# Attention in a fused attention and expert kernel: whole row tiles as pipeline steps, and keys and queries turned into the outputs' bank

**Trace summary.** How to read it: one execution, slowest core, us unless ns; L and a number is a source line. 1 busy time by engine, 2 the same in 40 slices (tenths; PEclk the granted TensorE clock), 3 DMA queues, 4 the chain that set the end, 5 groups by cost and what they waited for, 6 DMA issues and landing times.

```text
span 1105.8 us, 19594 instructions
## 1 busy us (share of the span) xinstructions
PE 1078.0 (97%) x5911; PEld 877.4 (79%) x5912; DVE 918.4 (83%) x1844; ACT 594.0 (54%) x1060; POOL 259.6 (23%) x191
## 2 busy tenths in 40 slices
PE   6999999899999999999999999999999999999997
PEld 4777777688888888888788888888888888888885
DVE  6788888769999999999859979869977986987975
ACT  6888888323232323232356756546655665655663
POOL 1022111255767666465200001002001002000101
PEclk9999999999999999999999999999999999999999
DMA  8999771289887879697330010010010002000000
GB/s 200 242 298 277 183 200 45 78 265 292 270 282 265 287 238 311 204 319 262 113 135 1 1 40 39 1 39 38 0 39 38 0 0 77 0 0 10 29 1 39
DMA packets 155755, 142.54 MB, mean 129 GB/s; under 512 B 106160, under 2 KB 122032, under 8 KB 154672
## 3 DMA queue, kind: packets, MB, share of 16 engines
q0 software_dynamic: 27584, 92.48, 24.2%
q1 hardware_dynamic: 127824, 49.19, 17.7%
q10 hardware_dynamic: 288, 0.13, 0.0%
HBM read 118.70 MB, written 23.32 MB: 128 GB/s over the span
## 4 chain that ended last, share of the span: by engine, by line
PE 70%; DVE 8%; ACT 1%; DMA 1%; issue 1%; POOL 0%; POOLq 0%; ACTq 0%; DVEq 0%
PE bank L1177 23%; PE bank L1179 23%; PE bank L1178 23%; DVE bank L1698 1%; DVE poly L1804 1%; DVE poly L1802 1%; PE bank L1249 1%; DVE poly L1817 1%; DVE gl L1826 1%; DVE quot_a L1796 0%; DVE quot_a L1820 0%; DVE quot_a L1811 0%; DVE w_lo L1772 0%; DMA routed_x<-xt,slot_now 0%; DVE quot_b L1820 0%
## 5 line engine op out<-in xcount | busy, mean ns | idle before, releaser
L1698 DVE STREAM_TRANSPOSE bank<-hbuf 32x256 f32<-32x256 f32 x464 | 211.5, 456 | 27.1 <-ACT hbuf L781 20.1
L499 POOL TENSOR_TENSOR w_lo<-stage,w_hi 128x2048 fp32r<-128x2048 f32 x32 | 147.6, 4613 | 68.7 <-DMA w_hi<-in_moe_w_dram 34.4
L1177 PE MATMUL bank<-w_hi,gh 128*128 128x512 f32 x384 | 150.5, 392 | 0.3 <-DVE gl L1826 0.3
L1177 PE MATMUL bank<-x2Th,w_hi 128*128 128x512 f32 x384 | 149.5, 389 | 0.5 <-DVE poly L1804 0.5
L1179 PE MATMUL bank<-w_hi,gl 128*128 128x512 f32 x384 | 149.5, 389 | 0.0
L1178 PE MATMUL bank<-w_lo,gh 128*128 128x512 f32 x384 | 149.5, 389 | 0.0
L1179 PE MATMUL bank<-x2Th,w_lo 128*128 128x512 f32 x384 | 149.4, 389 | 0.0
L635 POOL DMA_INDIRECT out_dram<-stage,ids x24 | 29.6, 1235 | 510.2 <-ACT stage L895 494.4
L1178 PE MATMUL bank<-x2Tl,w_hi 128*128 128x512 f32 x384 | 149.4, 389 | 0.0
L1177 PE MATMUL bank<-w_hi,xTh 128*128 (+1 forms) x240 | 93.4, 389 | 0.3 <-DVE xTl L1610 0.3
L1177 PE MATMUL bank<-w_hi,hTh 128*128 x240 | 93.5, 389 | 0.0
(11 more groups left out here) (228 smaller groups left out, 2219.3 us busy)
## 6 DMA issues: line engine op xcount, KB each, us to landing
w_hi<-in_moe_w_dram POOLq DMA_DIRECT2D x32, 1024.0 KB, 7.3
stage<-in_moe_w_dram POOLq DMA_DIRECT2D x32, 1024.0 KB, 8.5
routed_y<-ybuf SPq DMA_DIRECT2D x31, 256.0 KB, 3.9
xg<-routed_x SPq DMA_DIRECT2D x122, 64.0 KB, 4.6
x<-routed_y SPq DMA_DIRECT2D x6, 1056.0 KB, 5.1
kraw<-in_k_dram SPq DMA_DIRECT2D x24, 256.0 KB, 4.3
qraw<-in_q_dram SPq DMA_DIRECT2D x24, 256.0 KB, 4.6
vraw<-in_v_dram SPq DMA_DIRECT2D x24, 256.0 KB, 4.1
```

Source lines behind the costliest of these rows:

```text
L499: pool.tensor_tensor(w_lo[:, at:at + CH], stage[:, c % 2, :], w_hi[:, at:at + CH].bitcast(F32), ALU.subtract).then_inc(chunk_ready, 1)
L1177: pe.matmul(dst, lhs_hi, rhs_hi, start=first, stop=False)
L1698: ins = dve.transpose(HB_ps[q // 2][r * QD:(r + 1) * QD, :, q % 2 * QD:(q % 2 + 1) * QD], rows)
```

**Starting point.**

| what | value |
|---|---|
| time, median of three runs | 1106.95 us (1106.89 to 1107.42) |
| the profiled execution's own time | 1107.41 us |
| its span in the profile | 1105.8 us |
| PE (TensorE matmuls) busy | 1078.0 us, 97% |
| PEld (TensorE weight loads) busy | 877.4 us, 79% |
| DVE (VectorE) busy | 918.4 us, 83% |
| ACT (ScalarE) busy | 594.0 us, 54% |
| POOL (GpSimd) busy | 259.6 us, 23% |
| granted TensorE clock, mean | 0.998 |

**Task.**

```python
B, H, S, D = 4, 8, 768, 64            # batch, heads, sequence, head size
# n_global = 8, n_local = 96; all arrays float32
scores = q @ k.transpose(0, 1, 3, 2) / sqrt(D)
rel = pos[:, None] - pos[None, :]
keep = (pos[None, :] < n_global) | ((rel >= 0) & (rel < n_local))
scores = where(keep, scores + bias(head, distance), -1e9)
a = exp(scores - scores.max(-1))
x = (a / (a.sum(-1) + 1e-9)) @ v       # B, H, S, D -> 3072 rows of 512
x = experts(x)                         # argmax of x @ w_gate, relu(x @ w1[e]) @ w2[e]
out = g(x @ w_in) @ w_out              # g: a cubic over a quadratic
```

**Change tried.** A pipeline step becomes a whole row tile. TensorE makes all eight heads' scores together, turns keys, probabilities, queries, logits and outputs one after another, and then does all weighing products of the tile before. Keys and queries are turned into `O_ps` in place of `X_ps`; so the weighing waits until the queries have been copied out, and the key turn until the outputs have been. VectorE's list is ordered anew to match, its query copies go to ScalarE, and the subtraction of the low weight parts moves to GpSimd, in pairs of quarters between its stores of routed rows.

```diff
+            def turn_key(t):
+                b, i = divmod(t, QT)
+                pe.wait_ge(kq_in[i], 32 * (b + 1))
+                if t >= 3:
+                    pe.wait_ge(ot_sb, t - 2)
+                turn_into(O_ps, "k", b, i)
+
+            def turn_query(t):
+                if t > 0:
+                    pe.wait_ge(kt_sb, t + 1)
+                turn_into(O_ps if t > 0 else X_ps, "q", *divmod(t, QT))
...
             def weigh(u):
...
+                    if t + 2 < NT:
+                        pe.wait_ge(qt_sb, t + 3)
...
             def pe_steps():
-                for u in range(-2, NU + 9):
...
+                for t in STEPS:                      # range(-1, NT + 2)
+                    key, now, prev, row, pair = tile_at(t + 1), tile_at(t), tile_at(t - 1), tile_at(t - 2), rank_at(t)
+                    if now is not None:
+                        scores(2 * now)
+                        scores(2 * now + 1)
+                    if row is not None:
+                        logits_of(*divmod(row, QT))
...
+                    if key is not None:
+                        turn_key(key)
+                    if prev is not None:
+                        turn_probs(2 * prev)
+                    if key is not None:
+                        turn_query(key)
+                    if pair is not None:
+                        pe.wait_ge(lt_sb, row + 1)
+                        route_rank(*divmod(pair, QT // 2))
+                    if row is not None:
+                        turn_logits(*divmod(row, QT))
+                    if prev is not None:
+                        turn_probs(2 * prev + 1)
+                    if row is not None:
+                        turn_x(*divmod(row, QT), n=pair)
+                    if prev is not None:
+                        weigh(2 * prev)
+                        weigh(2 * prev + 1)
...
             def act_steps():
+                for t in STEPS:
+                    key, now, prev, row = tile_at(t + 1), tile_at(t), tile_at(t - 1), tile_at(t - 2)
                     if row is not None:
                         evac_o(*divmod(row, QT))
...
+                    if prev is not None:
+                        exps(2 * prev + 1, range(4))
+                    if t == 1:
+                        scale_window()
+                    if row is not None:
                         evac_logits(*divmod(row, QT))
                     if key is not None:
                         evac_k(*divmod(key, QT))
+                    if prev is not None:
+                        evac_pt(2 * prev)
+                    if now is not None:
+                        exps(2 * now, (0,))
+                    if key is not None:
+                        evac_q(*divmod(key, QT))
+                    if prev is not None:
+                        evac_pt(2 * prev + 1)
+                    if now is not None:
+                        exps(2 * now, (1, 2, 3))
+                    if key is not None and key % QT <= 1:
+                        copy_lead(*divmod(key, QT))
...
             def dve_steps():
+                for t in STEPS:
+                    now, prev, row, old = tile_at(t), tile_at(t - 1), tile_at(t - 2), tile_at(t - 3)
+                    placed, picked = rank_at(t), pick_at(t)
+                    if old is not None and old < LAST - 1:
+                        normalise(*divmod(old, QT))
+                    if now is not None:
+                        maxes(2 * now)
+                    if now == 0:
+                        maxes(1)
                         window_table()
                         scale_window()
+                    if prev is not None:
+                        invert(*divmod(prev, QT))
+                        evac_pt(2 * prev)
                     if row is not None:
                         weigh_logits(*divmod(row, QT))
                     if placed is not None:
                         read_ranks(*divmod(placed, QT // 2))
                     if row is not None:
                         sum_logits(*divmod(row, QT))
+                    if now is not None and now > 0:
+                        maxes(2 * now + 1, (0, 1))
+                    if prev is not None:
+                        evac_pt(2 * prev + 1)
+                    if now is not None and now > 0:
+                        maxes(2 * now + 1, (2, 3))
                     if placed is not None:
                         place_pair(*divmod(placed, QT // 2), placed % 2, 1 - placed % 2)
+                    if picked is not None:
                         pick(*divmod(picked, QT // 2), picked % 2)
-                    if low in LOW_AT:
-                        low_part(*divmod(LOW_AT.index(low), 4))
...
             def batch(b, first=False, last=False):      # GpSimd
...
-                    if (b, i) == (1, 4):
-                        next_part(3)
+                    if (b, i) in LOW_AT:
+                        c, n = LOW_AT[b, i]
+                        low_parts(c, (n, n + 1))
+                        if n == 2 and c < 2:
+                            next_part(c + 2)
```

More of the change, by code:

```diff
@@ L266, in later, with tile_at, rank_at, pick_at @@
             return not isinstance(b, int) or b > 0
[L268 to L279, removed]
-            for u in range(-2, NU + 9):
[L281 to L296, removed]
+        STEPS = range(-1, NT + 2)
+        def tile_at(t):
+            return t if 0 <= t < NT else None
+        def rank_at(t):
+            n = (t - 4) // 2
+            return n if t % 2 == 0 and 0 <= n < LAST // 2 else None
+        def pick_at(t):
+            n = (t - 3) // 2
+            return n if t % 2 == 1 and 0 <= n < LAST // 2 else None
         XREAD = {"k": kt_sb, "q": qt_sb, "g": lt_sb, "x": x_ready, "l": lg_read, "r": rank_read}
@@ L301, in build_program, with x_bank_free @@
             XORDER_FULL += [("q", i), ("g", i), ("x", i), ("l", i)] + ([("r", i // 2)] if i % 2 else [])
-        def x_bank_free(eng, kind, b, i, full=False):
-            if full and (kind, i) == ("k", 0):
+        def x_bank_free(eng, kind, b, i):
+            if (kind, i) == ("k", 0):
                 eng.wait_ge(rank_read, b * (QT // 2) + 1)
-            elif full:
+            else:
                 kk, ii = XORDER_FULL[XORDER_FULL.index((kind, i)) - 1]
                 eng.wait_ge(XREAD[kk], b * (QT // 2) + ii + 2 if kk == "r" else b * QT + ii + 1)
[L310 to L314, removed]
         @block.sync
@@ L556, in first_part, with low_parts @@
                 fetch(c, expert_src(0)[c], XK[c])
+            def low_parts(c, pieces):
+                pool.wait_ge(chunk_in[c % 2], 16 * (c // 2 + 1))
+                pool.wait_ge(hi_in[c], 16)
+                for n in pieces:
+                    at = c * CH + n * CH // 4
+                    ins = pool.tensor_tensor(w_lo[:, at:at + CH // 4], stage[:, c % 2, n * CH // 4:(n + 1) * CH // 4],
+                                             w_hi[:, at:at + CH // 4].bitcast(F32), ALU.subtract)
+                    if n == 3:
+                        ins.then_inc(chunk_ready, 1)
+            LOW_AT = {(1, 0): (0, 0), (1, 2): (0, 2), (1, 4): (1, 0), (2, 0): (1, 2), (2, 2): (2, 0), (2, 4): (2, 2), (3, 0): (3, 0),
+                      (3, 2): (3, 2)}
             def batch(b, first=False, last=False):
@@ L584, in _ @@
             batch(0, True)
-            next_part(2)
             for b in range(1, B - 1):
@@ L648, in evac_k @@
                 own = kslots[:, :, i * KS + GL:(i + 1) * KS]
-                act.activation(own, X_ps[:, :].rearrange("p (j n) -> p j n", j=H // 2), ACT.Copy).then_inc(kt_sb, 1)
+                act.activation(own, O_ps[:, :].rearrange("p (j n) -> p j n", j=H // 2), ACT.Copy).then_inc(kt_sb, 1)
             def copy_lead(b, i):
@@ L661, in evac_q @@
                 act.wait_ge(qt_ps, b * QT + i + 1)
-                src = X_ps if later(b) or i > 0 else PT_ps[1]
+                src = O_ps if later(b) or i > 0 else X_ps
                 act.activation(qT[:, i % 2, :, :], src[:, :].rearrange("p (j n) -> p j n", j=H // 2),
@@ L719, in normalise_last, with scale_window @@
                 mul.then_inc(x_ready, 1)
+            def scale_window():
+                act.wait_ge(dist_ready, 1)
+                for h in range(H // 2, H):
+                    mul = act.activation(bias[:, h, :], tmpw[:, 3, :], ACT.Copy, scale=slope(h))
+                mul.then_inc(bias_ready, 1)
             def act_steps():
-                for u in range(-2, NU + 9):
-                    key, query, row = tile_of(u + 2), tile_of(u + 1), tile_of(u - 5)
+                for t in STEPS:
+                    key, now, prev, row = tile_at(t + 1), tile_at(t), tile_at(t - 1), tile_at(t - 2)
                     if row is not None:
                         evac_o(*divmod(row, QT))
-                    if query is not None and u not in (1, 3) and not dve_query(query):
-                        evac_q(*divmod(query, QT))
                     if row == LAST:
@@ L730, in act_steps @@
```

(83 more changed lines are left out.)

**Estimate beforehand.** TensorE was taken to bound the attention stage at 8.1 us a tile; 0.8 less for shape changes plus 0.3 of waits gives 7.6, saving 11 us over 22 tiles, less 3: 1107 - 8 = 1099 us, between 1090 and 1111.

**After the run.** New time over old: 1.0074, so slower.

The changed kernel takes 1114.99 us (median of four runs, 1114.01 to 1116.85) against 1106.92 us before (also of four): a ratio of 1.0074 (95% interval 1.0057 to 1.0091), slower by about 8 us. The profiled execution took 1116.85 us, its span is 1115.3 us, 9.5 us longer than before, and the mean granted clock is 0.992 instead of 0.998.

A forecast was written before the change was run, and what follows sets the result against it.

The forecast's parts named there:

- The low parts leave VectorE, which isn't the limit.: Attention stage: subtracting low weight parts leaves VectorE, busy 96.9 of 120 us and not the limit; no cost was charged.
- The gain of the order alone: Attention stage: whole-tile steps take about 7.6 us a tile, 0.5 less, over some 22 tiles 11 us.
- 3 us at the start and the end: Attention's start and end: 3 us charged, as the last four exponentials, 2 us, wait with no next scores to fill TensorE.
- waits on ScalarE: Attention steps: TensorE waits for ScalarE's key copy and another copy before the next probability turns; 0.3 us a tile allowed.
- fewer changes of the weight shape: TensorE's weight loads in attention: about four shape changes a tile instead of eight, about 0.2 us each, removing 0.8 us.
- ScalarE's chain through the shared bank: Attention: ScalarE's in-order work, 6.8 us plus four 0.45 us waits, sets 8.6 us a tile, 1121 us; slower 0.24.

**Why the prediction was wrong, and where it was right.**

The forecast was 1099 us, 8 us faster; the kernel is 8 us slower.

The main cause is that the subtraction of the first expert's low weight parts, moved to GpSimd, holds VectorE. Each pair of subtractions takes GpSimd 2.5 us; a small VectorE instruction that reads and writes SBUF, the scaling of the maxima in seven of the eight pairs, 0.17 us otherwise, doesn't finish until the pair has, and lasts up to 3.2 us. VectorE works in order, so the copy of the turned probabilities behind it comes late and TensorE waits for it, in the two longest steps for about 2 us, after which it ran for 3.7 us at a granted clock of 0.54 in the first of them. Six steps of the attention between tiles 11 and 21 last 8.3 to 11.4 us instead of 6.8 to 7.5. With the low parts back on VectorE alone the kernel took 1100.92 us, and with GpSimd's subtractions kept but the scaling and the addition of 1e-9 behind it gone 1100.13 us, against 1114.99.

- The step that failed: "The low parts leave VectorE, which isn't the limit." The move was priced at nothing. It costs 14 us in the whole-tile order (1114.99 against 1100.92) and 19.7 us when it is made in the old order alone (1127.21 against 1107.53). The forecast took off the work that VectorE would lose and charged nothing for what GpSimd would do beside it.
- The Trainium skill, page "SBUF — State Buffer", section "Who interferes with whom", has the rule: VectorE and GpSimd share one pair of SBUF ports, held exclusively; a VectorE `tensor_scalar` can enter a mode that needs both of its port pairs, and a `tensor_tensor` with two SBUF inputs contends with a GpSimd instruction that reads SBUF, while a `tensor_reduce`, or an instruction with at most one SBUF input outside those modes, doesn't. The traces agree: a scaling of 128x4 took 3.08 us and a two-input comparison 2.97 us beside the subtractions, a reduction 0.27 us and a copy out of PSUM 0.69 us. They also show the wait to span both subtractions of a pair, about 1.25 us each.
- The gain of the order alone came out near its forecast of 0.5 us a tile over 22 tiles, less 3 us at the start and the end, 8 us. With the low parts on VectorE the stretch from tile 3 to tile 23 shrank from 162.3 to 151.5 us, 0.54 us a tile, the scores of tile 3 began 1.6 us later (31.19 against 29.57 us; 29.84 in the changed kernel), and from the scores of tile 23 to the first product of the experts it took 0.7 us longer (30.54 against 29.85): 8.4 us net in the profiled executions, 6.6 in the medians. That it fits so closely is partly luck. The forecast took 0.8 us a tile off and gave 0.3 back for waits on ScalarE, and the waits that came instead were for VectorE, which still had the low parts. With the low parts on GpSimd and nothing held in that stretch it was 148.7 us, 0.68 us a tile. The rest of that gain was lost at the end: from the scores of tile 23 to the first product of the experts it took 33.9 us, as the last pair held the picking of experts for 1.9 us and the granted clock behind it was 0.50 to 0.54 from 198 to 205 us. So the time was 1100.13 us, no better.
- The gain goes with fewer changes of the weight shape, as forecast: an undisturbed step has four gaps in the loads, against about eight a tile before, and lasts 7.5 to 7.6 us for a full tile, 8.3 before. From tile 3 to tile 23 the weight loads stood still between groups for about 34 us before and 23 us with the low parts on VectorE, close to the 10.8 us gained; no run changed the number of shape changes alone.
- ScalarE's chain through the shared bank, named as the way to slower, wasn't it: from 25 to 185 us TensorE waited 1.1 us in all for a key copy in the changed kernel (11.1 us for VectorE's copy of the probabilities), and 0.8 us with the low parts on VectorE.
- The loss adds up too. From tile 3 to tile 23 the changed kernel lost 12.5 us against the run with the low parts on VectorE (164.0 against 151.5). Two more pairs came after the scores of tile 23: the seventh, at 197.2 us, held the scaling again, and the last, at 212.5 us, fell into the end of the attention, where VectorE picks the experts of the last rows. From the scores of tile 23 to the first expert product it took 35.8 us instead of 30.5. That makes 17.8 us, against 18.0 between the spans of the two profiled executions (1115.3 and 1097.3); the medians differ by 14.

**What to carry to other kernels.**

Before work moves to an idle engine, ask what that engine shares with the one it leaves: here GpSimd was 23% busy and the work was off the critical path, yet each pair of its subtractions held VectorE for as long as the pair lasted. Look in the list of the engine that stays for small SBUF-to-SBUF instructions near the moved work; an instruction of unusual length in the trace that ends together with one of another engine is the sign. And time the two halves of a change apart: here one was worth 7 us less and the other up to 20 us more.

**What the runs showed of the hardware that was not expected.**

- VectorE's wait begins ahead of the subtraction's row: the scaling that began at 92.27 us was held although the subtractions begin at 92.81, while GpSimd's indirect store ran; in all seven pairs that held the scaling it began first, by 0.05 to 0.7 us. Such a store alone holds nothing: with no subtraction behind it, a scaling at 77.12 us took 0.17 us beside a store from 76.81 to 77.81. Why the wait begins early was not tried; GpSimd's rows are rough in time.
- The wait spans both subtractions of a pair: VectorE didn't get its turn between them.
- The reductions aren't held. At the end of the attention, beside the last pair, in the timeline of the changed kernel:

```profile
212.48 2.50 POOL L544 TENSOR_TENSOR w_lo<-stage,w_hi 128x512 fp32r<-128x512 f32 x2
212.65 0.28 DVE L1476 TENSOR_REDUCE xt<-lgw 128x8 f32<-128x64 f32 x1
212.96 0.17 DVE L1486 TENSOR_REDUCE small<-xt 128x2 f32<-128x16 f32 x1
213.16 1.85 DVE L1488 TENSOR_TENSOR small<-xt,small 128x16 f32<-128x16 f32 x1
```

Two reductions pass at 0.28 and 0.17 us; the comparison with two SBUF inputs ends at 215.01 us, with the pair (214.98).
